# Sinkhorn's ups and the two passages between layers: a generated order of instructions replaced by a written one

### What is the reference?

```python
x = attention(q, k, v)                 # 4 x 8 heads, 576 tokens, chunks of 64; gives x: 2304 x 512
def moe(x, w_gate, w1, w2):            # 8 experts, w1 512 x 1024, w2 1024 x 512
    P = np.exp(x @ w_gate - (x @ w_gate).max())
    for _ in range(8):                 # Sinkhorn
        P /= P.sum(1, keepdims=True) + 1e-09
        P /= P.sum(0, keepdims=True) + 1e-09
        P *= N / E
    out = 0
    for e in range(E):
        out += P[:, e:e + 1] * (np.maximum(x @ w1[e], 0.0) @ w2[e])
    return out
def moe2(x, w1, w2, w3, w_out):        # the second layer, 512 -> 768 -> 512
    return np.maximum(np.maximum(x @ w1, x @ w2), x @ w3) @ w_out
```

### What was edited?

The word list `FIRST` goes on to up 9 with Sinkhorn, `scale` and the first merges in it; a second list gives the passage to layer two (from the last up of layer one to the third of layer two, for each block), a third one the passage to the next block (the last up of layer two and four ups of the next block). The words' numbers are counted from the block's own; `*` is the whole width. No piece of work is added or dropped. The rules that made these stretches are gone, and the waits of two VectorE functions follow the new order (T3 may now come before T1).

```diff
@@ -267,72 +267,78 @@
         FIRST = """
...
-            d2.0 v16 lo3.12 m3.4 c3.21 t17 lo3.22 d2.1 g16 lo3.21 v17 d2.2 g17 load2.5 load1.6
...
+            d2.5 g15 t16 n17 w1s.4 c3.22 d2.0 v16 lo3.12 m3.4 c3.21 t17 lo3.22 d2.1 g16 lo3.21 v17 d2.2 g17 load2.5 load1.6 m4.1
+            gmax0 d3.3 m4.5 d3.4 gmax1 w1a.5 w1s.5 m4.2 m4.6 d3.5 m4.3 c4.11 c4.12 d3.0 m4.7 w2.4 lo4.11 gmax2 c4.22 lo4.12 d3.1
+            m4.4 c4.21 gmax3 lo4.22 lo4.21 load1.7 load2.6 gmax4 d3.2 w1a.6 m5.1 rows0 w1s.6 colsd0 m5.5 d4.3 cols0 m5.2 m5.6
+            c5.11 lo5.11 d4.4 m5.3 w2.5 load1.8 load2.7 d4.5 load1.9 c5.12 m5.7 c5.22 lo5.12 d4.0 w1a.7 m5.4 lo5.22 c5.21 lo5.21
+            d4.1 d4.2 rows1 colsd1 m6.1 d5.3 d5.4 rows2 m6.5 cols1 m6.2 m6.6 c6.11 d5.5 m6.3 colsd2 w2.6 lo6.11 cols2 d5.0 m6.7
+            c6.12 c6.22 lo6.12 rows3 load1.10 w1s.7 w1a.8 lo6.22 d5.1 m6.4 d5.2 cols3 m7.1 d6.3 load2.8 w1s.8 m7.5 colsd3 d6.4
+            m7.2 m7.6 c6.21 c7.11 rows4 m7.3 m7.7 lo6.21 load1.11 lo7.11 w2.7 c7.12 c7.22 w1a.9 cols4 lo7.12 lo7.22 d6.5 d6.0
+            colsd4 m7.4 rows5 colsd5 c7.21 m8.1 w2.8 m8.5 d6.1 cols5 d6.2 m8.2 lo7.21 c8.11 rows6 d7.3 m8.6 d7.4 lo8.11 load2.9
+            m8.3 w1s.9 c8.12 colsd6 m8.7 c8.22 cols6 rows7 d7.5 d7.0 w1a.10 lo8.12 colsd7 lo8.22 m8.4 scale0 m9.1 w1s.10 cols7
+            d7.1 scale1 scale2 c8.21 m9.5 lo8.21 m9.2 load2.10 scale3 load1.12 c9.11 scale4 m9.6 m9.3 load2.11 d7.2 c9.12 scale5
+            d8.3 lo9.11 m9.7 c9.22 merge3 lo9.12 d8.4 d8.5 m9.4 lo9.22 d8.0 c9.21 d8.1 lo9.21 w2.9 d8.2 merge4
         """
-
...
-        def with_sinkhorn(step, s):
-            if s == EARLY_STEPS:
-                extra = {2: [("gmax", 0)], 5: [("gmax", 1)], 7: [("gmax", 2)], 9: [("gmax", 3)], 11: [("gmax", 4)]}
-            else:
-                it = 2 * (s - EARLY_STEPS - 1)
-                extra = {0: [("rows", it)], 5: [("cols", it)], 6: [("colsd", it), ("rows", it + 1)], 11: [("cols", it + 1)],
-                         12: [("colsd", it + 1)]}
-            got, units = [], 0
-            for x in step:
-                got.append(x)
-                if x[0] in "md":
-                    got += extra.pop(units, [])
-                    units += 1
-            assert not extra
-            return got
-
-        SINK_STEPS = range(EARLY_STEPS, EARLY_STEPS + 1 + SINKHORN_STEPS // 2)
+        SECOND = """
+            w2.1 m0.1 m0.5 d0.0 m0.2 w1a.2 m0.6 c0.11 w1s.2 m0.3 lo0.11 m0.7 c0.12 lo0.12 c0.22 d0.3 d0.1 lo0.22 m0.4 c0.21
+            load1.4 hA0 d0.4 lo0.21 d1.0 d1.3 turn.0 d1.4 h220 tT30 w1a.3 turn.3 l220 d1.1 tT10 turn.4 h221 load1.5 tT31 w1s.3
+            tT20 d0.2 lA0 hA1 tT40 hT0 lA1 turn.1 tT11 d1.2 d0.5 hA2 load1.6 tT21 tT41 lT0 hT1 turn.2 d1.5 lA2 tT12 l221 turn.5
+            hT12 lT1 m1.1 tT22 lT12 tT42 h222 tT32 m1.2 hT22 hT32 m2.1 m1.5 lT22 m1.6 c1.11 l222 m1.3 m1.7 lT32 m2.2 hT42 c1.12
+            lo1.11 w2.2 lT42 c1.22 m1.4 w1a.4 m2.5 c1.21 m2.6 w1s.4 m2.3 lo1.12 c2.11 c2.12 lo1.22 lo1.21 load2.3 m2.7 lo2.11
+            c2.22 m3.1 lo2.12 m2.4 w1a.5 lo2.22 c2.21 lo2.21 xload.0 m3.5 m3.2 c3.11 m3.6 lo3.11 w1s.5 m3.3 c3.12 m3.7 lo3.12
+            c3.22 m4.1 load1.7 lo3.22 mlo3.12 m3.4 c3.21 lo3.21 mlo3.22 mlo3.11 mlo3.21 load2.4
+        """
+        NEXT = """
+            w1a.2 load1.4 m0.5 m0.2 m0.6 m0.3 h21* c0.11 hT1* c0.12 m0.7 lo0.11 lo0.12 hT2* c0.22 h22* lT1* load2.3 lo0.22 l21*
+            mlo0.12 d0.1 d0.2 hT3* m0.4 m1.1 m1.5 c0.21 load1.5 lT2* mlo0.22 hT4* m1.2 l22* lT4* load2.4 m1.6 m1.3 mlo0.11 lo0.21
+            w1s.2 c1.11 lT3* c1.12 d1.3 d1.4 lo1.11 m1.7 w1a.3 w2.2 c1.22 d1.5 mlo0.21 w1s.3 m1.4 m2.1 load2.5 lo1.12 d1.0 m2.5
+            lo1.22 d1.1 w1a.4 c1.21 w2.3 m2.2 lo1.21 m2.6 load1.6 c2.11 d1.2 d2.3 m2.3 m2.7 load2.6 c2.12 lo2.11 c2.22 w2.4 w1s.4
+            lo2.12 d2.4 d2.5 m2.4 d2.0 m3.1 w1a.5 lo2.22 d2.1 d2.2 c2.21 m3.5 m3.2 c3.11 d3.3 m3.6 d3.4 m3.3 lo2.21 c3.12 lo3.11
+            d3.5 w2.5 load1.7 d3.0 m3.7 c3.22 d3.1 d3.2 m3.4 m4.1 m4.5 c3.21 m4.2 lo3.12 lo3.22 c4.11 m4.6 d4.3 m4.3 c4.12 w1s.5
+            lo3.21 lo4.11 d4.4 m4.7 w1a.6 c4.22 d4.5 m4.4 c4.21 load2.7 lo4.12 lo4.22 d4.0 d4.1 lo4.21 w1s.6 load1.8 d4.2
+        """
+        def entry(word, u, n, i):
+
+            if word[:2] in ("tT", "hA", "hT", "h1", "h2", "lA", "lT", "l1", "l2"):
+                return ("x" + word[0], i, word[1:-1], None if word[-1] == "*" else int(word[-1]))
+            kind = next(k for k in ("load1", "load2", "xload", "w1a", "w1s", "w2", "lq", "lk", "lv", "lg", "mlo", "lo", "gmax", "rows", "colsd",
+                                    "cols", "scale", "merge", "turn", *"qktsenvgxmcd") if word.startswith(k))
+            numbers = word[len(kind):].lstrip(".").split(".")
+            first = int(numbers[0]) + (u if kind in UP_KINDS else n if kind in DOWN_KINDS else i if kind == "xload" else 0)
+            if kind == "turn":
+                return (kind, i // 2, first)
+            if kind in ("c", "lo", "mlo"):
+                return (kind, first, numbers[1])
+            return (kind, first, *(int(x) for x in numbers[1:]))
...
+        FIRST_UPS, SECOND_UPS, NEXT_UPS = 10, 3, 4
         MERGE_STEPS = range(2 * QUARTS + 1, 2 * QUARTS + 4)
+        order = [entry(word, 0, 0, 0) for word in FIRST.split()]
         for b in range(NB):
-            for s in range(UPS_E):
+            for s in range(NEXT_UPS if b else FIRST_UPS, UPS_E - 1):
                 u = b * UPS + s
-                n = b * DOWNS + s - 1
-                if b == 0 and s < EARLY_STEPS:
-                    continue
-                before = [(n, t) for t in TILES] if u else []
-                if s == UPS_E - 1:
-                    before = [None, (n, 0), None, (n, 3), None, (n, 1)]
-                step = expert_step(u, before)
-                if b == 0 and s in SINK_STEPS:
-                    step = with_sinkhorn(step, s)
-                if b and s == 0:
-                    for x, lo, hi in ((("m", u, 1), "21", "T2"), (("m", u, 5), "T2", "22"), (("c", u, "11"), "22", "T3"),
-                                      (("m", u, 6), "T3", "T4"), (("lo", u, "12"), "T4", None)):
-                        at = step.index(x)
-                        step[at + 1:at + 1] = [("xl", 2 * b, lo, None)] + ([("xh", 2 * b, hi, None)] if hi else [])
-                if b == 0 and s == 2 * QUARTS:
-                    step += [("scale", t) for t in range(TPB)]
+                step = expert_step(u, [(b * DOWNS + s - 1, t) for t in TILES])
                 if b == 0 and s in MERGE_STEPS:
                     first = 2 * (s - MERGE_STEPS[0])
                     at = [i for i, x in enumerate(step) if x[0] == "lo"]
@@ -340,35 +346,21 @@
                     at = [i for i, x in enumerate(step) if x[0] == "lo"]
                     step[at[2] + 1:at[2] + 1] = [("merge", TILES[first + 1])]
                 order += step
-
-            n, i, u = b * DOWNS + UPS_E - 1, 2 * b + 1, b * UPS + UPS_E
-            prep, prep_s = prepare(u)
-            order += [("d", n - 1, 4), *prep, ("d", n, 0), *prep_s, ("d", n, 3), ("d", n, 4), ("turn", b, 0), ("turn", b, 3),
-                      *operands(i, "hA0 h220 tT10 tT20 lA0"), ("d", n, 1), ("turn", b, 4), *operands(i, "tT30 tT40 hT0 l220"),
-                      ("d", n - 1, 2), ("turn", b, 1), *operands(i, "hA1 h221 lT0"), ("d", n, 2),
-                      *operands(i, "tT11 tT21 lA1 tT31 tT41"), ("d", n - 1, 5), ("turn", b, 2), *operands(i, "hA2 hT1 lA2 l221"), ("d", n, 5),
-                      ("m", u, 1), *operands(i, "lT1"), ("turn", b, 5), ("m", u, 2), *operands(i, "h222 tT12 hT12 tT22 lT12 hT22 l222 lT22"),
-                      ("m", u + 1, 1), *operands(i, "tT32 hT32 tT42 lT32 hT42 lT42")]
-            for g in range(QUARTS2):
-                for j in range(3):
-                    u = b * UPS + UPS_E + 3 * g + j
-                    n = b * DOWNS + UPS_E + g - 1 if g else None
-                    more = g < QUARTS2 - 1 or j < 2
-                    step = maxout_step(u, n, (2 * j, 2 * j + 1), (g, j) == (0, 0), not more)
-                    if b < NB - 1 and (g, j) == (0, 1):
-                        step += [("xload", 2 * b + 2)]
-                    if b < NB - 1 and g:
-                        i = 2 * b + 2
-                        extra = {(1, 0): {"11": [("xt", i, "T1", None)]}, (1, 1): {"11": [("xt", i, "T2", None)]},
-                                 (1, 2): {"11": [("xt", i, "T3", None)]}, (2, 0): {"11": [("xt", i, "T4", None), ("xh", i, "11", None)]},
-                                 (2, 1): {"11": [("xl", i, "11", None)]},
-                                 (2, 2): {"11": [("xh", i, "T1", None)], "12": [("xl", i, "T1", None)]}}[g, j]
-                        for c in extra:
-                            at = step.index(("c", u, c))
-                            step[at + 1:at + 1] = extra[c]
-                        if not more:
-                            step += [("xh", i, "21", None)]
-                    order += step
```

(67 more changed lines are left out.)

### What did one profiled run look like?

How to read it: one execution, slowest core, us unless ns; L and a number is a source line. 1 busy time by engine, 2 the same in 40 slices (tenths; PEclk the granted TensorE clock), 3 DMA queues, 4 the chain that set the end, 5 groups by cost and what they waited for, 6 DMA issues and landing times.

```text
span 1908.5 us, 28966 instructions
## 1 busy us (share of the span) xinstructions
PE 1884.8 (99%) x10603; PEld 1692.3 (89%) x10603; DVE 1065.9 (56%) x1766; ACT 795.9 (42%) x1442; POOL 1221.8 (64%) x1228
## 2 busy tenths in 40 slices
PE   8999999999999999999999999999999999999999
PEld 8888888888888988888888888898888888888898
DVE  5556865555556665555555555656555555555555
ACT  6643334343334443344333334444433333343442
POOL 4655567666665986666666666697666666666673
PEclk9999999999999999999999999999999999999999
DMA  9652222222222222222122122322222222222210
GB/s 200 157 129 71 66 78 78 67 67 67 67 67 89 78 98 69 67 67 66 67 67 67 67 67 67 100 68 98 67 67 67 67 66 67 67 67 67 78 45 34
DMA packets 159644, 146.59 MB, mean 77 GB/s; under 512 B 60944, under 2 KB 130064, under 8 KB 159248
## 3 DMA queue, kind: packets, MB, share of 16 engines
q1 hardware_dynamic: 159504, 144.74, 25.2%
HBM read 136.86 MB, written 7.86 MB: 76 GB/s over the span
## 4 chain that ended last, share of the span: by engine, by line
PE 93%; DVE 2%; POOL 2%; issue 1%; ACT 1%; DMA 1%; SPq 0%; DVEq 0%; ACTq 0%; POOLq 0%
PE banks L1126 16%; PE banks L1127 15%; PE banks L1128 15%; PE banks L1150 14%; PE banks L1148 14%; PE banks L1149 14%; PE banks L1059 1%; POOL w1c L647 1%; PE banks L1039 1%; PE banks L1082 1%; PE banks L1074 1%; DMA rows_k<-in_k 1%; DVE xc L859 0%; PE banks L1046 0%; DVE t_sum L854 0%
## 5 line engine op out<-in xcount | busy, mean ns | idle before, releaser
L945 DVE SCALAR_TENSOR_TENSOR acc<-banks,prob,acc 128x512 f32<-128x512 f32 x507 | 380.6, 751 | 521.3 <-PE banks L1150 521.2
L1126 PE MATMUL banks<-xc,w1c 128*128 128x384 f32 x1594 | 541.9, 340 | 8.7 <-DVEq L1003 3.0
L1127 PE MATMUL banks<-xc,w1c 128*128 128x384 f32 x1594 | 537.8, 337 | 0.0
L1128 PE MATMUL banks<-xc,w1c 128*128 128x384 f32 x1594 | 536.3, 336 | 0.0
L647 POOL TENSOR_TENSOR w1c<-w_sum,w1c 128x512 fp32r<-128x512 f32 x246 | 319.5, 1320 | 322.2 <-ACT w1c L710 322.2
L1148 PE MATMUL banks<-w2c,h_sb 128*128 128x512 f32 x1260 | 497.2, 395 | 5.3 <-POOL w2c L653 3.1
L1150 PE MATMUL banks<-w2c,h_sb 128*128 128x512 f32 x1260 | 499.1, 396 | 0.0
L1149 PE MATMUL banks<-w2c,h_sb 128*128 128x512 f32 x1260 | 496.5, 394 | 0.0
L760 ACT ACTIVATE h_sb<-banks 128x384 fp32r<-128x384 f32 x384 | 188.8, 492 | 681.1 <-DVE banks L877 235.5
L653 POOL TENSOR_TENSOR w2c<-raw,w2c 128x512 fp32r<-128x512 f32 x210 | 268.1, 1298 | 223.3 <-ACT w2c L716 223.3
L1126 PEld LDWEIGHTS banks<-xc,w1c 128*128 128x128 f32 x1594 | 299.9, 188 | 49.7 <-DVE banks L883 10.3
(11 more groups left out here) (102 smaller groups left out, 1718.9 us busy)
## 6 DMA issues: line engine op xcount, KB each, us to landing
raw<-in_moe_w SPq DMA_DIRECT2D x219, 512.0 KB, 4.1
raw<-in_moe_w_out SPq DMA_DIRECT2D x9, 512.0 KB, 3.8
out<-acc SPq DMA_DIRECT2D x18, 256.0 KB, 2.0
rows_q<-in_q SPq DMA_DIRECT2D x16, 256.0 KB, 4.9
rows_k<-in_k SPq DMA_DIRECT2D x16, 256.0 KB, 5.1
rows_v<-in_v SPq DMA_DIRECT2D x16, 256.0 KB, 4.8
x_dram<-x_ring SPq DMA_DIRECT2D x12, 256.0 KB, 2.9
xr<-x_dram SPq DMA_DIRECT2D x2, 1536.0 KB, 6.6
```

The source lines that it names most:

```text
L945: ins = nc.vector.scalar_tensor_tensor(row, y, prob[:, m, e:e + 1], row, ALU.mult, ALU.add)
L1126: nc.tensor.matmul(dst, w_hi, xs[:, kt, HI, :], start=opens and kt == 0, stop=False, skip_group_check=True)
L1127: nc.tensor.matmul(dst, w_hi, xs[:, kt, LO, :], start=False, stop=False, skip_group_check=True)
L1128: last = nc.tensor.matmul(dst, w_lo, xs[:, kt, HI, :], start=False, stop=kt == 1, skip_group_check=True)
```

### What were the times without the change?

| | us |
|---|---|
| median of 3 runs | 1909.85 (1909.0 to 1910.2) |
| the profiled execution, its own time | 1910.52 |
| its span | 1908.5 |
| TensorE busy in the span | 1884.8 (99%) |
| VectorE, ScalarE, GpSimd busy | 1065.9, 795.9, 1221.8 |
| TensorE busy from 1188 to 1228 us (block 1, passage to layer two) | 38.43 of 40.00 |
| from 1288 to 1328 us (block 1, passage to the next block) | 37.95 of 40.00 |
| from 1790 to 1830 us (block 2, passage to layer two) | 38.81 of 40.00 |
| from 1830 us to 1908 us (the end of block 2) | 75.05 of 78.00 |
| from 320 to 585 us and from 725 to 1188 us (plain ups and downs) | 265.00 of 265.00, 463.00 of 463.00 |

### Faster or slower?

New time over old: 0.994, so faster.

The changed kernel took 1897.32 us (1896.87 to 1899.49, six runs) against 1909.99 us for the kernel before (1909.0 to 1910.2, six runs): 12.7 us less, ratio 0.994 with a 95% interval of 0.993 to 0.995. The profiled execution took 1896.94 us, with a span of 1895.2 us against 1908.5 us.

The account below looks back on a forecast made before the run. The prediction took TensorE to bound the kernel, so only its idle time in the reordered stretches could be won. Its terms, 3.5 + 1.2 + 2.0 - 1.0 = 5.7 us, gave 1904.2 us, range 1899 to 1911.

Parts of the forecast that it names:

- the term for the passage to the next block: Passage to the next block: new x's operands go ahead of the corners TensorE waited for; 2.0 of 4.1 us back.
- The bound that the sum rested on: Whole kernel: only time in which TensorE runs dry inside the reordered stretches can be won, 14.6 us, 0.8% of the time.
- The term for Sinkhorn's ups: Sinkhorn's part: rescalings spread over up 9 and divisions spread more evenly, VectorE having room; 3.5 us of 6.5 back.
- The three waits named: Sinkhorn's part: two waits for a bank VectorE had yet to free, 3.0 us; a tile held by five rescalings, 1.9 us.
- The term for the passages to layer two: Three passages to layer two: same chain kept (last tile added, turned, halved); 1.2 of 4.0 us taken.
- The loss of 1.0 us to new waits: Where an in-order engine now stands before a later piece: new waits give back an estimated 1.0 us.
- The way to the slower side: Six products without a down short banks, GpSimd's w1 or w2 late; passages lose 1 to 2 us each; 1914 us; slower: 0.12.

### Why was the prediction too small?

**The direction and the place were right, the size was not.** Forecast were 5.7 us less (1904.2 us, range 1899 to 1911); measured were 12.7 us less, 1897.3 us. The main cause of the outcome is the passage to the next block: TensorE's starts there lost 3.5 us in each of the two passages before and 0.2 and 0.1 us after, 6.7 us of the 13.3 us between the two spans. With that list alone the kernel took 1902.8 us against 1908.9 us. Sinkhorn's ups gave 5.6 us in the traces, and alone 1904.0 us against 1908.9 us; the passage to layer two alone made no difference (1909.5 against 1908.9 us). The three differences sum to 10.4 us. That 12.7 us were measured for all has in part to do with the kernel before, which was at 1910.0 us there and 1.1 us lower on the chip of the parts; the 1.2 us left were not taken apart. The step of the forecast that failed most is the term for the passage to the next block (2.0 us, half of its idle time, where 6.7 us came back); the next is the clock, a term that it left out.

**The bound that the sum rested on was wrong, though the whole gain stayed under it.** The forecast took TensorE's idle time in the touched stretches, 14.6 us, for all that could be won. In the two passages to the next block that idle time is 4.1 us, and 6.7 us were won. Measured by the starts of its matmuls, the kernel before lost 35.2 us from 143 us on where the idle time was 14.8 us (5.5 us of the 35.2 us are differences of under 0.02 us for one start, which plain stretches have too). A wait costs some 0.27 us beyond its idle time: the modelled end of the matmul before hides 0.17 us, and the second start comes 0.1 us late. Waits of less than 0.17 us show no idle time. The 14.6 us also held 1.5 us behind Sinkhorn's part, a wait for the down's weights near 297 us, in a stretch whose order did not change: that wait is still 1.5 us.

**The term for the passage to the next block, 2.0 us of 4.1 us, measured 6.7 us.** Besides the bound, the share was wrong: the forecast took half of it, and all came back. No single part does it. With the next block's operands made earlier, alone, the kernel took 1907.5 us against 1908.0 us (1.4 us less at the same clock): two waits of products became two waits of tiles. With the down's weights ahead, alone, the wait for them went, 1.0 us in each passage. With the last down's tiles behind five products it took 1915 us against 1908 us, with or without the two other edits; in the profile of the tiles alone the clock stood at 1.2 GHz for 10.2 us, so about 5 us of that time are the clock's, by an estimate. What made the difference in the written list was what it puts last: with three pieces of the second layer's maxima and one half of an up's weights put back ahead of the new operands, and all else as written, the kernel went from 0.997 to 1.003 of the time before, some 12 us. So the written order of products and tiles alone does not carry the gain. Not all of the 12 us is waiting: the clock stood at 1.2 GHz for 10.2 us in that profile, against 3.4 us with the list as written, about 3.4 us of time. VectorE, busy 20.1 of 25 us in that passage before, has to do the operands first and the maxima, needed only by late tiles, afterwards; and by the traces GpSimd has to be still meanwhile, which was not tried alone. In the written list GpSimd stands for 11.8 us, and the subtraction of x that reads the big buffer takes 0.96 us; before it took 1.27 us at the median, with the pieces put back up to 2.01 us. How the gain divides between queue and slower instructions was not tried piece by piece; with the pieces put back, TensorE waited 1.5 us in each passage behind the longer queue and 2.2 us behind the slower instructions.

**The term for Sinkhorn's ups, 3.5 us, measured 5.6 us.** The three waits named (two for a bank, one behind the rescalings in one piece) went, 5.5 us of lost starts at them, and 1.5 us at new waits for the row division came in their place: 4.0 us, close to the term. The other 1.6 us are the clock, which the forecast had left out. Behind the longest wait, 1.93 us, the granted clock stood at 1.2 GHz for 3.4 us, which cost 1.6 us of starts in that execution. Of 28 executions of the kernel before, 14 had a clock below full and were 1.35 us slower; with Sinkhorn's part written out, alone or with the two passages, 16 executions of 16 had the full clock. Which wait the clock falls behind is not fixed: in one execution it fell behind the bank wait of 1.72 us. With the longest wait alone taken away the clock was below full in 3 executions of 11, so taking that one away is not enough; with all three gone it did not happen. (The forecast read the rescalings as five, 4.56 us; VectorE's timeline has six, 5.24 us.)

**The term for the passages to layer two, 1.2 us, measured 0.9 us in the traces and nothing by itself.** The reading of its chain was right, the gain expected from it was not: the chain from the last tile's add through transpose, copy and halving stayed, and its wait of 0.8 us only moved from the first product to the last transpose.

**The loss of 1.0 us to new waits** measured 2.5 us of idle time: 1.1 us for the row division, and 0.4 to 0.5 us at the second layer's first tile in each of the three blocks. These losses are already taken off in the measured terms above; the gains beside them were larger than forecast. The way to the slower side, at 1914 us, was a run of products that leaves the banks short and finds GpSimd's weights late; it did not happen in the written list. The last down's tiles behind five products came out at its time, 1915 us, but by another way: TensorE waited 3.5 us for VectorE's operands and 0.5 us for a bank in the first passage, and the clock fell behind that.

### What carries over to other kernels?

When TensorE is "99% busy", measure what it loses by the distance of its starts, not by its idle time: here 35.2 us against 14.8 us, and each wait taken away gives its idle time and about 0.27 us. Compare with a plain stretch first, as some of the difference is there too (5.5 us here). On an in-order engine that is 80% busy in a passage, moving one kind of work earlier mostly moves the wait (1.4 us won by the trace, of 4 us expected); the list has to say what comes last as well, on every engine. GpSimd, beside which VectorE's subtractions took up to 2.01 us instead of 0.95 us, should be quiet meanwhile. A standstill of TensorE of 1.7 to 2.2 us can cost 1.6 us and more on top through the clock, in some executions and not in others, so look at the granted clock of all runs and not of one.

### What did the runs show of the hardware?

**VectorE and GpSimd.** A VectorE subtraction with both inputs in SBUF slows down while GpSimd works: over 128x768, 0.95 us on the mean of 12 with no GpSimd instruction under way (kernel after), 1.20 us on the mean of 12 wholly beside one (kernel before); over 128x384, 0.55 us (12) and 0.93 us (19 that ran at least nine tenths of their time beside one), both in the kernel before. An addition over 128x384 with one input in PSUM does not: 0.57 us (96) and 0.56 us (24). By line, the subtractions from the big buffer of x, before, after, and in the written passage with four pieces put back (min/median/max ns):

```profile
L859 DVE TENSOR_TENSOR xc<-xr,xc x4: 1124/1271/1421, 695.8 to 1303.1; 128x768 fp32r<-128x768 f32 x4
```

```profile
L852 DVE TENSOR_TENSOR xc<-xr,xc x4: 951/956/960, 684.7 to 1287.4; 128x768 fp32r<-128x768 f32 x4
```

```profile
L887 DVE TENSOR_TENSOR xc<-xr,xc x4: 959/1484/2012, 688.6 to 1301.6; 128x768 fp32r<-128x768 f32 x4
```

The Trainium skill, page "SBUF — State Buffer", section "Who interferes with whom", has this as a rule: a VectorE instruction with two SBUF inputs contends with a GpSimd instruction that reads SBUF, while one with at most one SBUF input, outside the perf modes that use two ports, does not. These traces agree on both halves, with the numbers above.

**The clock after a short standstill.** The fall to the lower level within 0.5 us of TensorE's restart, behind standstills of 1.93 us and of 1.72 us, for 3.4 us each time, and in only 14 of 28 executions, was not expected. With four pieces put back the lower level lasted 6.8 us in one passage, behind standstills of 1.50 and 2.21 us, and 3.4 us in the other, behind two of the same lengths.
